# Attention scores of the first three chunks from stacked operands, and the output splits of pairs 4 to 15 moved beside the experts

### What is the reference?

```python
scores = scale * np.matmul(q, k.transpose(0, 1, 3, 2))
mask = block_i >= block_j                      # blocks of 64 tokens
scores = np.where(mask, scores, -1000000000.0)
scores = scores - np.max(scores, axis=-1, keepdims=True)
attn = np.exp(scores)
attn = attn / (np.sum(attn, axis=-1, keepdims=True) + 1e-09)
x = np.matmul(attn, v)                         # then heads side by side: (2304, 512)

for e in range(4):
    h = np.maximum(x @ w1[e], 0.0)
    out += p[:, e:e + 1] * (h @ w2[e])         # p: the normalised gates
```

### What does the change do?

For pairs 2 to 15, chunks 0 to 2: DMAs copy the halves of q and k above each other, so that one matmul contracts over 128 partitions: `q_both` is q_hi over q_lo, against `k_twice`, k_hi over k_hi; `q_mask` is q_hi over three rows of ones, against `k_mask`, k_lo over three rows of the mask value. A chunk then takes two matmuls for each head. Twelve DMAs of 64 partitions x 384 words are issued for each pair. q and k have four slots and are split two pairs ahead on GpSimd; those of pair 1 are split by ScalarE and VectorE in iteration 0. VectorE clears the lower halves of the mask operands at the start. The outputs of all pairs are kept unsplit in the place of x_lo; those of pairs 0 to 3 are split in the attention loop, and those of pairs 4 to 15 in steps of the experts (x_hi on ScalarE, x_lo on VectorE). The loads of the first expert weights are issued in another order.

```diff
+        x_raw, _ = place("x_raw", [P, KC * N], F32, top)
         x_lo, top = place("x_lo", [P, KC * N], F32R, top)
...
-        LATE_SPLIT = (3, 5)
+        EARLY = PER_BATCH
+        LATE_SPLIT = {}
+        for n, steps in enumerate(((5, 7, 9, 11), (3, 5, 7, 9), (3, 5, 7, 9))):
+            for i, step in enumerate(steps):
+                LATE_SPLIT[n * STAGES + step] = EARLY + n * PER_BATCH + i
...
+            def stack(p):
+                r, c = p % 2, p % QK_SLOTS
+                sp.wait_ge(qk_ready, split(p))
+
+                if p >= STACKED + 2:
+                    sp.wait_ge(scores_ready, CHUNKS * (p - 1))
+                q, k = slice(0, TW), slice(QW, QW + TW)
+                for h in range(2):
+                    head = slice(h * D, (h + 1) * D)
+                    for dst, src in ((q_both[r][0:D, h, :], qk_hi[c][head, q]), (k_twice[r][0:D, h, :], qk_hi[c][head, k]),
+                                     (k_twice[r][D:P, h, :], qk_hi[c][head, k]), (q_both[r][D:P, h, :], qk_lo[c][head, q]),
+                                     (q_mask[r][0:D, h, :], qk_hi[c][head, q]), (k_mask[r][0:D, h, :], qk_lo[c][head, k])):
+                        sp.dma_start(dst.bitcast(F32), src.bitcast(F32)).then_inc(stacked[r], 16)
...
-            for p in range(2, PAIRS):
+            for p in range(1, PAIRS):
+                if p > 1:
+                    load_v(p)
                 if p + 1 < PAIRS:
-                    load_qk(p + 1)
-                load_v(p)
-                if p == PAIRS - 3:
-                    load_w1(0)
+                    stack(p + 1)
+                if p + 3 < PAIRS:
+                    load_qk(p + 3)
+                if p == PAIRS - 2:
+
+                    sp.wait_ge(scores_ready, CHUNKS * (PAIRS - 2))
                     load_w1(1)
                     load_w2(0)
+                if p == PAIRS - 1:
+                    sp.wait_ge(scores_ready, CHUNKS * (PAIRS - 1))
+                    load_w1(0)
...
-                if t > 2:
+                if 2 < t < EARLY + 3:
                     x_lo_of(t - 3)
...
-                if t + 1 < PAIRS:
-                    split_qk(t + 1)
+                if t > 0 and t + 2 < PAIRS:
+                    split_qk(t + 2)
                 if t < PAIRS:
                     split_v(t)
+                if t == 0:
+                    split_qk(2)
...
-                if t > 2 and now:
+                if 2 < t < EARLY + 3:
                     x_hi_of(t - 3)
                 if now:
                     exp(t, 1, (1,))
+                if t == 0:
+
+                    act.wait_ge(qk_loaded[1], 16)
+                    nc.scalar.mul(qk_hi[1][:, 0:QW], qk_raw[1][:, 0:QW], SCALE).then_inc(qk_second, 1)
+                    nc.scalar.copy(qk_hi[1][:, QW:QK], qk_raw[1][:, QW:QK]).then_inc(qk_second, 1)
...
+                if s in LATE_SPLIT:
+                    x_hi_of(LATE_SPLIT[s])
...
+            for r in range(2):
+                for t in (q_mask, k_mask):
+                    nc.vector.memset(t[r][D:P, :, :].bitcast(F32), 0.0).then_inc(masks_zeroed, 1)
...
+                if p >= STACKED and c < TALL:
+                    for h in range(2):
+                        for n, (x, y) in enumerate(((q_both, k_twice), (q_mask, k_mask))):
+                            last = nc.tensor.matmul(banks[:, b + h, 0:(c + 1) * P], x[p % 2][:, h, c * P:(c + 1) * P],
+                                                    y[p % 2][:, h, 0:(c + 1) * P], start=n == 0, stop=n == 1)
+                    last.then_inc(scores_ready, 1)
+                    return
```

More of the change, by code:

```diff
@@ L78, in block_attention_moe @@
         x_moved, top = place("x_moved", [P, S], F32, top)
-        x_sum, top = place("x_sum", [P, 2, S], F32, top)
+        mask_ones, top = place("mask_ones", [P, 3 * P], F32, top)
         gate = [None] * 2
@@ L118, in place_h @@
             return top
+        weights = top
         for r in range(2):
@@ L137, in block_attention_moe, with place_qk @@
         above = top
[L139 to L142, removed]
+        STACKED = 2
+        TALL = 3
+        TW = TALL * P
+        QK_SLOTS = 4
+        qk_hi, qk_lo, qk_raw = [None] * QK_SLOTS, [None] * QK_SLOTS, [None] * QK_SLOTS
+        q_both, q_mask, k_twice, k_mask = [None] * 2, [None] * 2, [None] * 2, [None] * 2
+        def place_qk(r, top):
             qk_hi[r], top = place(f"qk_hi{r}", [P, QK], F32R, top)
@@ L145, in block_attention_moe, with place_stack @@
             qk_lo[r], top = place(f"qk_lo{r}", [P, QK], F32R, top)
+            return top
+        def place_stack(r, top):
+            q_both[r], top = place(f"q_both{r}", [P, 2, TW], F32R, top)
+            q_mask[r], top = place(f"q_mask{r}", [P, 2, TW], F32R, top)
+            k_twice[r], top = place(f"k_twice{r}", [P, 2, TW], F32R, top)
+            k_mask[r], top = place(f"k_mask{r}", [P, 2, TW], F32R, top)
+            return top
+        top = place_stack(0, weights)
+        for r in range(2):
+            top = place_qk(r, top)
+        assert top <= shared - 4 * E * UNIT
+        top = shared
+        v_split, v_raw = [None] * 2, [None] * 2
+        for r in range(2, 4):
+            top = place_qk(r, top)
         assert top >= first_hidden
@@ L162, in block_attention_moe @@
         pT_lo, top = place("pT_lo", [P, 2, PT], F32R, top)
+        top = place_stack(1, top)
         top = max(top, above)
@@ L195, in block_attention_moe @@
         first_loaded = [sem(f"first_loaded{n}") for n in range(4)]
-        qk_loaded = [sem(f"qk_loaded{r}") for r in range(2)]
+        qk_loaded = [sem(f"qk_loaded{r}") for r in range(QK_SLOTS)]
+        qk_second = sem("qk_second")
+        qk_second_lo = sem("qk_second_lo")
+        stacked = [sem(f"stacked{r}") for r in range(2)]
+        masks_cleared = sem("masks_cleared")
+        masks_zeroed = sem("masks_zeroed")
+        masks_made = sem("masks_made")
+        masks_placed = sem("masks_placed")
         qk_first = sem("qk_first")
@@ L267, in scores_of, with stacks, split @@
             return banks[:, b + h, 0:(c + 1) * P] if c < FULL else banks[:, b:b + 2, 0:HALF]
+        STACKS = 12
+        def stacks(p):
+            return stacked[p % 2], 16 * STACKS * ((p - STACKED) // 2 + 1)
+        def split(p):
+            return 2 * (p - STACKED + 1)
         def x_cols(p):
@@ L355, in load_qk, with place_masks @@
             def load_qk(p):
-                wait(sp, scores_ready, CHUNKS * (p - 1))
-                sp.dma_start(qk_raw[p % 2][:, :], qk[p]).then_inc(qk_loaded[p % 2], 16)
+                wait(sp, scores_ready, CHUNKS * (p - QK_SLOTS + 1))
+                sp.dma_start(qk_raw[p % QK_SLOTS][:, :], qk[p]).then_inc(qk_loaded[p % QK_SLOTS], 16)
+            def place_masks():
+                sp.wait_ge(masks_made, 2)
+                sp.wait_ge(masks_zeroed, 4)
+                for r in range(2):
+                    for h in range(2):
+                        sp.dma_start(q_mask[r][D:D + TALL, h, :].bitcast(F32), mask_ones[0:TALL, 0:TW]).then_inc(masks_placed, 16)
+                        sp.dma_start(k_mask[r][D:D + TALL, h, :].bitcast(F32), x_moved[0:TALL, 0:TW]).then_inc(masks_placed, 16)
+            def stack(p):
[10 more added lines that the diff above has]
+                        sp.dma_start(dst.bitcast(F32), src.bitcast(F32)).then_inc(stacked[r], 16)
             def load_v(p):
@@ L445, in _ @@
             load_v(0)
+            load_qk(2)
+            place_masks()
             load_v(1)
-            load_qk(2)
-            for p in range(2, PAIRS):
+            load_qk(3)
+            for p in range(1, PAIRS):
+                if p > 1:
+                    load_v(p)
                 if p + 1 < PAIRS:
-                    load_qk(p + 1)
-                load_v(p)
-                if p == PAIRS - 3:
-                    load_w1(0)
+                    stack(p + 1)
[3 more added lines that the diff above has]
+                    sp.wait_ge(scores_ready, CHUNKS * (PAIRS - 2))
                     load_w1(1)
                     load_w2(0)
+                if p == PAIRS - 1:
+                    sp.wait_ge(scores_ready, CHUNKS * (PAIRS - 1))
+                    load_w1(0)
                 if p == 3:
@@ L492, in _, with make_masks @@
             nc.gpsimd.memset(prob_sum[:, FULL, 1, 0:1], 1.0).then_inc(zeroed, 1)
+            def make_masks():
+                nc.gpsimd.memset(mask_ones[0:TALL, 0:TW], 0.0).then_inc(masks_cleared, 1)
+                nc.gpsimd.memset(x_moved[0:TALL, 0:TW], 0.0).then_inc(masks_cleared, 1)
+                ones = mask_ones[0:TALL, 0:TW].rearrange("p (c w) -> p c w", w=P)[:, :, 0:BLOCK]
+                masked = x_moved[0:TALL, 0:TW].rearrange("p (c w) -> p c w", w=P)[:, :, BLOCK:P]
+                for n, (at, value) in enumerate(((ones, 1.0), (masked, MASKED))):
+                    pool.wait_ge(masks_cleared, n + 1)
+                    nc.gpsimd.affine_select(out=at, in_=at, compare_op=ALU.not_equal, fill=value, base=0,
```

(56 more changed lines are left out.)

### What did one profiled run look like?

The page is one execution under the profiler, slowest core; times in us unless marked ns, Lnnn a source line. Parts: engine busy times, 40 slices in busy tenths (PEclk is TensorE's granted clock), DMA queues, the critical chain, the costliest instruction groups (busy, mean ns, idle before and its releaser), DMA issues.

```text
span 964.4 us, 16462 instructions
## 1 busy us (share of the span) xinstructions
PE 952.8 (99%) x6306; PEld 850.6 (88%) x6306; DVE 753.9 (78%) x1284; ACT 503.7 (52%) x937; POOL 169.5 (18%) x225
## 2 busy tenths in 40 slices
PE   8999999999999999999999999999999999999998
PEld 7888888888999899998999999899998999999997
DVE  6999999999999998666667866666786766677765
ACT  7999999954454444434434433343443334344543
POOL 7799988810000000000000000000000000000000
PEclk9999999999999999999999999999999999999999
DMA  3342334047566557876656676665667666565752
GB/s 108 87 136 86 85 89 148 15 145 249 179 198 225 184 196 249 251 226 207 217 182 202 205 255 224 207 216 176 202 210 237 224 208 209 180 205 186 238 193 92
DMA packets 71582, 176.79 MB, mean 183 GB/s; under 512 B 27088, under 2 KB 28624, under 8 KB 71504
## 3 DMA queue, kind: packets, MB, share of 16 engines
q1 hardware_dynamic: 71504, 175.73, 56.5%
HBM read 154.18 MB, written 21.53 MB: 182 GB/s over the span
## 4 chain that ended last, share of the span: by engine, by line
PE 92%; ACT 3%; DVE 2%; issue 2%; DVEq 0%
PE banks L1138 41%; PE banks L1282 33%; PE banks L1098 5%; PE banks L1243 5%; PE banks L1119 4%; PE banks L1077 3%; ACT probs L611 2%; ACT x_moved L622 1%; DVE x_sum L799 1%; DVE pT_lo L790 1%; PE banks L1130 1%; PE banks L1158 0%; PE banks L1083 0%; DVE neg_max L765 0%; DVE total L933 0%
## 5 line engine op out<-in xcount | busy, mean ns | idle before, releaser
L664 ACT CAST h_hi<-h_sum 128x512 fp32r<-128x512 f32 (+2 forms) x224 | 145.9, 652 | 366.2 <-DVE h_sum L873 232.2
L1282 PE MATMUL banks<-w_hi,h_hi 128*128 128x256 f32 x896 | 253.6, 283 | 0.0
L1282 PE MATMUL banks<-w_lo,h_hi 128*128 128x256 f32 x896 | 253.5, 283 | 0.0
L1282 PE MATMUL banks<-w_hi,h_lo 128*128 128x256 f32 x896 | 253.0, 282 | 0.0
L1138 PE MATMUL banks<-x_lo,w_hi 128*128 128x512 f32 (+1 forms) x640 | 237.5, 371 | 0.1
L1138 PE MATMUL banks<-x_hi,w_lo 128*128 128x512 f32 (+1 forms) x640 | 236.9, 370 | 0.0
L1138 PE MATMUL banks<-x_hi,w_hi 128*128 128x512 f32 (+1 forms) x640 | 235.4, 368 | 0.0
L873 DVE SCALAR_TENSOR_TENSOR h_sum<-banks,gate 128x512 f32<-128x512 f32 (+1 forms) x160 | 101.9, 637 | 135.2 <-PE banks L1138 135.1
L1282 PEld LDWEIGHTS banks<-w_hi,h_lo 128*128 128x128 f32 x896 | 171.5, 191 | 5.3 <-DVE w_lo L849 0.2
L1282 PEld LDWEIGHTS banks<-w_lo,h_hi 128*128 128x128 f32 x896 | 171.5, 191 | 4.9
L1282 PEld LDWEIGHTS banks<-w_hi,h_hi 128*128 128x128 f32 x896 | 171.5, 191 | 0.0
(11 more groups left out here) (104 smaller groups left out, 1229.4 us busy)
## 6 DMA issues: line engine op xcount, KB each, us to landing
w_raw<-w SPq DMA_DIRECT2D x131, 512.0 KB, 3.7
w_hi<-sums_d SPq DMA_DIRECT2D x48, 512.0 KB, 5.7
w_lo<-sums_d SPq DMA_DIRECT2D x48, 512.0 KB, 6.5
w_late<-w SPq DMA_DIRECT2D x29, 512.0 KB, 4.3
qk_raw<-qk SPq DMA_DIRECT2D x15, 608.0 KB, 3.8
sums_d<-w_hi SPq DMA_DIRECT2D x16, 512.0 KB, 5.6
sums_d<-w_lo SPq DMA_DIRECT2D x16, 512.0 KB, 6.7
v_raw<-v SPq DMA_DIRECT2D x32, 160.0 KB, 2.9
```

The costliest lines, as they stand in the source:

```text
L664: nc.scalar.copy(h_hi[r][:, first:end, 0:half], h_sum[r][:, first:end, 0:half]).then_inc(h_hi_done, 1)
L1282: last = nc.tensor.matmul(banks[:, P_BANK[p], words], x[r][:, a, tokens], y[r][:, w, :], start=i == 0 and t == 0 and m == 0, stop=i == STA ...
```

### What were the times without the change?

| | before |
|---|---|
| median of 3 runs | 967.22 us (967.15 to 967.58) |
| the profiled execution: time, span | 966.23 us, 964.4 us |
| PE busy, share of the span | 952.8 us, 99% |
| DVE busy | 753.9 us, 78% |
| ACT busy | 503.7 us, 52% |
| POOL busy | 169.5 us, 18% |
| chain that ended last | PE 92%, ACT 3%, DVE 2%, issue 2% |

### What was expected?

The prediction took PE, ACT and DVE as nearly full in the attention loop, with VectorE becoming the floor at about 10.9 us. It summed 967.2 - 7 + 2.5 = 962.7 us, range 958.5 to 967.5 us.

### What happened to the run time?

The kernel now needs 0.85% more time.

| | before | after |
|---|---|---|
| median of 4 runs | 967.35 us (967.15 to 967.58) | 975.82 us (973.66 to 978.30) |
| ratio to before | 1 | 1.0085, 95% interval 1.0066 to 1.0103 |
| profiled execution: time, span | 966.23, 964.4 us | 978.30, 976.5 us |
| PE, DVE, ACT, POOL busy | 952.8, 753.9, 503.7, 169.5 us | 957.6, 766.0, 504.9, 153.7 us |

A forecast was written before the change was run, and what follows sets the result against it.

The forecast's parts named there:

- VectorE as the floor: Attention loop: with PE and ACT relieved, VectorE sets about 10.9 us per iteration; gain 0.35 us for five pairs, 0.6 for nine.
- TensorE saves 0.5 to 0.8 us for each of 14 pairs: Scores of chunks 0 to 2: stacked matmuls and fewer changes between half and full height save PE 0.5 to 0.8 us per pair.
- ScalarE loses 0.68 us: Attention loop: ACT is rid of x_hi's 0.68 us, but only for pairs 4 to 15.
- About 2 us lost at the start: First iterations: four clears overfill VectorE's 1.55 us gap, pair 1's splits come between row maxima with 1.16 us idle; 2 us lost.
- The DMA share in the loop is 0.31: Attention loop: DMA share is 0.31, against 0.73 in the first expert steps, so the copies have room.
- The strongest way to the other side: Twelve copies per pair, queued behind v's load, land late: 1 us wait in 14 pairs, about 976 us; slower by over 0.2%: 0.13.
- 0.5 us lost in the experts: First expert steps: VectorE, busy 33.68 of 35 us, gets a subtraction of about 0.8 us every second step; 0.5 us in all.

### Why was the prediction wrong?

The kernel went from 967.35 to 975.82 us, where 962.7 us was predicted. The main cause is what stacking needs, not the stacked matmuls: q and k must be split two pairs ahead, and that makes the first two iterations slow; and the copies that stack q and k come late when the gates are loaded beside them. With the scores made in the old way, no copies and no clears, but the splits still two pairs ahead (the look-ahead), the kernel took 971.51 us (969.43 to 971.91); with the look-ahead undone as well, 965.91 us (965.07 to 966.04): the look-ahead costs 5.6 us. With the gates' load moved behind the loop and the rest of the change kept it took 970.85 us, 5.0 us less than 975.82. Against these stood a gain in the loop of 0.06 us for each iteration. The stacked scores themselves, without the collision, changed nothing that can be told: 970.85 us with them, with their copies and clears and with the gates' load moved, 971.51 us without any of it. The parts were taken from different kernels, so they need not add up to 8.5 us exactly.

Point by point:

- **VectorE as the floor, at about 10.9 us for an iteration of 11.7, and so 0.35 to 0.6 us gained for each of 14 pairs, 7 us in all.** Right in the engine, wrong in the number, and with this step the predicted gain fell. VectorE's busy time, 44.47 of 48 us, was taken for the shortest iteration it allows. But an engine that takes its work in a fixed order also has its waits in it. In six iterations of the changed kernel, from 105 to 175 us, VectorE's idle times are these (total, times, longest):

```profile
DVE sum_eps L875 <- ACT probs L707: 2.2, 6, 0.4
...
DVE x_raw L899 <- ACT x_moved L721: 1.2, 6, 0.2
```

  VectorE is busy for 10.84 us of an iteration of 11.66. The waits are 0.57 us, in two waits for ScalarE which come in every iteration, and the other 0.25 us are short gaps between instructions. There was no 0.8 us to be had. With stacked scores and without them the period (the time from one pair's first scores to the next pair's) is 11.66 us, and with 0.68 us less on ScalarE (pairs 7 on) it is 11.66 us as well. With 0.47 us taken from VectorE, by scaling only 64 of 512 output columns, it fell to 11.35 us. So VectorE's order is shown to be part of what sets the period; what sets it at 11.35 us is not shown.

- **TensorE saves 0.5 to 0.8 us for each of 14 pairs.** Too much. Chunk 2 takes 0.78 us instead of 0.84, where 0.7 was estimated, and PE's busy time fell by 0.33 us for each iteration. Half-height matmuls of two heads partly overlapped before (0.84 us for six products and the mask, where six at 0.17 us would be 1.02), so that three products in place of two cost less than the count says. It made no difference to the time: the period is 11.66 us with the stacked scores and without them.

- **ScalarE loses 0.68 us, for pairs 4 to 15, which raises the gain to 0.6 us for each of nine pairs.** The relief is there (43.09 us busy in 48, after 45.25), the gain is not: the period is 11.66 us before and after the relief sets in. With only the late output splits and the new order of loads the kernel took 965.91 us, 1.2 us less than the 967.11 us of the kernel before beside it. The 0.06 us that the loop gained is not ScalarE's relief, as in that kernel the period is 11.65 to 11.67 us from pair 2 on, also in the four iterations from pair 3 to 6 in which ScalarE still makes x_hi; where it comes from stays open.

- **About 2 us lost at the start.** The places were right, the clears and pair 1's splits between the row maxima; the size was wrong. It is 7.6 us by pair 2 in the profile. The clears cost pair 0 1.39 us. For the splits, the 1.16 us of idle time that the prediction set against them lies before the maximum of chunk 2; they come behind it, where VectorE was idle for only 0.50 us. It also left out what follows: the maximum of chunk 3 moves by 3.2 us, from 10.33 to 13.51 us, TensorE waits for VectorE (0.72 and 0.92 us), and its matmuls then stay at the slow length through most of the next iteration. The same matmul of 288 columns, in the first and in the second iteration of the changed kernel:

```profile
13.66 0.68 PE L1203 MATMUL banks<-qk_hi 128*128 128x288 f32 x2
...
30.60 0.43 PE L1203 MATMUL banks<-qk_hi 128*128 128x288 f32 x2
```

  The same matmul in the kernel before, in the first iteration:

```profile
11.77 0.42 PE L1079 MATMUL banks<-qk_hi 128*128 128x288 f32 x2
```

  Before, it has the short length at 11.77 us already; after the change only from about 28.6 us on. Iteration 1 takes 14.86 us instead of 11.05. That the slow length follows TensorE's waits is seen best with the clears moved to GpSimd: the length is short at 11.8 us (0.43 us), two waits of 1.24 and 1.02 us follow, and the granted clock is 0.50 from 16 to 24 us. In that kernel pairs 0 to 2 start 1.4 to 1.6 us earlier. How long the slow length lasts also varies: with only the gates' load moved, which touches nothing before pair 4, it ended at 24.3 us and pair 2 began 1.6 us earlier. How much of the 7.6 us is the clock and how much the order on VectorE was not separated. With pair 1's splits given back to GpSimd and the look-ahead kept, TensorE waits 3.98 us for GpSimd and the time stays at 970.61 us: one pair's splits more in the first two iterations cost about the same on either side.

- **The DMA share in the loop is 0.31, so the copies have room.** True of the average and false of one stretch. With the copies the share in the loop is 0.70; the 1 MB of gates came on top of it, the queue's share was 100.2% from 66 to 84 us, and the four issues of the gates held up the issuing queue for 1.86 us. The copies of pair 6 needed 4.8 to 6.4 us to land (2.1 to 3.5 us with the gates moved away), TensorE waited 3.09 us, and its granted clock was 0.50 for some 6 us after. Together 5.2 us in the profile.

- **The strongest way to the other side**, late copies in each of 14 pairs, gave 976 us by its sum. The time came out there by coincidence: late copies held TensorE once, for 3.09 us, and most of the rest is the start.

- **0.5 us lost in the experts.** Not even that was lost: from pair 15's scores to the end the changed kernel takes 786.1 us, after 786.4 us before, and in the windows from 240 us on PE is busy for all of the time.

### What carries over to other kernels?

An engine's busy time is not the shortest period it allows: read its timeline over one iteration and add the waits that its fixed order brings each time. Where that sum was the period, here, relief of TensorE and of ScalarE gave nothing. Before you make operands a pair earlier, look at the first two iterations by themselves, since whoever does that work there has no iteration before it to hide in, and TensorE, once it has waited there, may run what follows at the slow length (0.68 us for a matmul that otherwise takes 0.43). And before you add steady DMA traffic to a loop, find the one-off transfers that share the engines and the issuing queue with it, and move them out.

### What did the runs show of the hardware?

- A copy from SBUF to SBUF of 64 partitions x 1.5 KB (96 KB) occupies the issuing queue for 0.6 us (12 of them 7 to 8 us of an iteration of 11.66), as much as a load of 608 KB, which took 0.59 us there:

```profile
115.50 0.60 SPq L431 DMA_DIRECT2D q_both<-qk_lo  x1
...
117.43 0.59 SPq L409 DMA_DIRECT2D qk_raw<-qk  x1
```

- The column of the granted clock can be silent about a slow start. In the changed kernel it reads 1.00 from 12 to 24 us (first line), and the matmuls there have the slow length (0.68 us for the pair of 128x288, which takes 0.43 us later). In the kernel with the gates loaded behind the loop, whose matmuls are as slow there, it reads 0.50 from 20 to 24 us (second line). In such a stretch the length of a known matmul tells the level:

```profile
12.00:24.00 12.00, 10.14 (x51) 7.82 (x49) 8.45 (x17) 7.29 (x24) 11.69 (x13) 1.00 0.56 144
```

```profile
20.00:24.00 4.00, 4.00 (x21) 3.01 (x20) 2.64 (x5) 2.73 (x10) 3.92 (x6) 0.50 0.65 156
```
